# Decayed attention with two expert layers: Lambda spread by a product, query decay by scans, and chunk 0's values issued right behind its scores

## The edit

Lambda is loaded as one row of 8 numbers on ScalarE's queue instead of a load onto 128 partitions at the head of the queue that loads queries and keys. A product of a row of ones with it puts the 8 values on all partitions, and two more, one for each half of the partitions, put the values of the head pairs there; VectorE copies the 12 columns out. The query decay table is made by four VectorE scans (a running product started at 1.0) instead of 8 products, one per head, and a ScalarE copy. Chunk 0's scores go by halves of heads (0 to 3, 4 to 7) into four banks, two for each half, so that masks and values go in the order of heads. TensorE's order becomes three warming products, the spread of Lambda, five warming products, scores of chunk 0, values and update of chunk 0, scores of chunks 1 and 2. The states of chunks 0 and 1 swap banks, with a wait for the low part of chunk 0's output ahead of chunk 1's update. The tile of ones is made by GpSimd instead of VectorE.

```diff
--- before.py
+++ after.py
@@ -30,8 +30,7 @@
 WSEM = 4
 WLOAD = 64
 ORDER = (0, 1, 4, 5, 2, 3, 6, 7)
-BY_PARITY = (0, 4, 2, 6, 1, 5, 3, 7)
-WARM = (7, 1)
+WARM = (3, 5)
 E = 8
 FE = 1024
 FC2 = FE // P
@@ -116,9 +115,10 @@
         k_dec = place("k_dec", [P, 2, H, D], F32)
         state = place("state", [P, PAIRS, D], F32)
         state_dec = place("state_dec", [P, PAIRS, D], F32)
-        lam_b = place("lam_b", [P, H], F32)
+        lam_1 = place("lam_1", [1, PAIRS, 2], F32)
+        one_row = place("one_row", [1, P], F32)
+        lam_b = place("lam_b", [P, H + PAIRS], F32)
         impulse = place("impulse", [P, P + 1], F32)
-        last_row = place("last_row", [P, D], F32)
         fill = place("fill", [P, (SLOTS + PAD) // P, 2], I32)
         zrow = place("zrow", [1, DM], F32)
         place = Placer(share_off, share_off + SHARE)
@@ -270,6 +270,10 @@
 
             return (4 - 2 * (n % 2)) if n < LEAD else 6
 
+        def first_scores(half):
+
+            return psum[:, 4 - 2 * half:6 - 2 * half, 0:2 * P]
+
         def out_of(b):
 
             return psum[:, b:b + 2, 0:2 * P]
@@ -280,7 +284,7 @@
                 return psum[:, score_bank(n), 0:PAIRS * D]
             if isinstance(n, int) and n == LEAD - 2:
                 return psum[:, score_bank(n):score_bank(n) + 2, 0:2 * D]
-            at = out_bank(n) + 1 if isinstance(n, int) else 7
+            at = out_bank(1 - n) + 1 if isinstance(n, int) and n < 2 else 7
             return psum[:, at, 2 * P:2 * P + PAIRS * D]
 
         def by_halves(x):
@@ -309,9 +313,11 @@
         s_imp = sem("impulse_made")
         s_ones = sem("ones_made")
         s_mask = sem("decay_mask_of_head_made")
-        s_qp = sem("query_decay_spread")
+        s_lam = sem("lambda_loaded")
+        s_spread = sem("lambda_spread")
+        s_one = sem("row_of_ones_made")
+        s_lamb = sem("lambda_on_all_partitions")
         s_tables = sem("query_decay_ready")
-        s_row = sem("row_select_made")
         s_fill = sem("scratch_filled")
         s_qk = [sem(f"qk_loaded{u}") for u in range(LEAD)]
         s_kv = [sem(f"kv_loaded{u}") for u in range(LEAD)]
@@ -430,7 +436,6 @@
             def load_kv(n, slot):
                 sp.dma_start(kv_of(slot).rearrange("p a b -> p (a b)"), attn_kv[n]).then_inc(s_kv[slot], 16)
 
-            sp.dma_start(lam_b[:], bass.AP(tensor=lam.tensor, offset=0, ap=[[0, P], [1, H]])).then_inc(s_in, 16)
             load_qk(0, 0)
             load_kv(0, 0)
             load_qk(1, 1)
@@ -587,19 +592,16 @@
 
         @block.gpsimd
         def _(pool):
+            nc.gpsimd.memset(ones[:], 1.0).then_inc(s_ones, 1)
             nc.gpsimd.memset(impulse[:], 0.0).then_inc(s_imp, 1)
             nc.gpsimd.memset(ident[:], 0.0).then_inc(s_chain, 1)
             pool.wait_ge(s_imp, 1)
             nc.gpsimd.affine_select(out=impulse[:, 0:P], in_=impulse[:, 0:P], compare_op=ALU.not_equal, fill=1.0, base=1 - P,
                                     pattern=[[1, P]], channel_multiplier=1).then_inc(s_imp, 1)
-            nc.gpsimd.memset(last_row[:], 0.0).then_inc(s_row, 1)
             nc.gpsimd.memset(before[:], 1.0).then_inc(s_chain, 1)
             pool.wait_ge(s_chain, 2)
             nc.gpsimd.affine_select(out=ident[:], in_=ident[:], compare_op=ALU.not_equal, fill=1.0, base=0,
                                     pattern=[[-1, P]], channel_multiplier=1).then_inc(s_chain, 1)
-            pool.wait_ge(s_row, 1)
-            nc.gpsimd.affine_select(out=last_row[:], in_=last_row[:], compare_op=ALU.not_equal, fill=1.0, base=1 - P,
-                                    pattern=[[0, D]], channel_multiplier=1).then_inc(s_row, 1)
             nc.gpsimd.affine_select(out=before[:], in_=before[:], compare_op=ALU.is_gt, fill=0.0, base=0,
                                     pattern=[[1, P]], channel_multiplier=-1).then_inc(s_chain, 1)
             pool.wait_ge(s_chain, 4)
@@ -637,7 +639,7 @@
             pool.sem_inc(s_qd, 1)
             pool.sem_inc(s_sd, 1)
             decay_k(0, 0, 0, 16)
-            pool.wait_ge(s_tables, 1)
+            pool.wait_ge(s_tables, PAIRS)
             for n in range(1, LEAD):
                 decay_q(n, n % 2, n, 16)
                 decay_k(n, n % 2, n, 16)
@@ -804,13 +806,12 @@
 
         @block.scalar
         def _(act):
+            act.dma_start(lam_1[:].rearrange("p a t -> p (a t)"), lam.rearrange("(o h) -> o h", o=1)).then_inc(s_lam, 16)
             act.sem_inc(s_up, 2)
             act.sem_inc(s_o, 2)
             act.sem_inc(s_el, 2 * FC2)
             for half in range(2):
                 act.sem_inc(s_el2[half], FC2)
-            act.wait_ge(s_qp, 1)
-            nc.scalar.activation(q_decay[:].rearrange("p a n -> p (a n)"), bank(0), ACT.Copy).then_inc(s_tables, 1)
             act.sem_inc(s_eh, 4 * FC2)
             act.sem_inc(s_ids, 16 * (PRE - 1))
             act.sem_inc(s_ids2, 16 * (PRE - 1))
@@ -832,7 +833,7 @@
                 nc.scalar.activation(by_bank(wo_hi[:, r, :]), in_rows(dense_raw(f, 1)), ACT.Copy).then_inc(s_woh, 1)
 
             for n in range(LEAD - 2):
-                attn(n, out_bank(n), shared=True)
+                attn(n, out_bank(n))
             act.wait_ge(s_wi0, WLOAD - 16)
             act.sem_inc(s_wd[0], WLOAD - 16)
             split_in(0, 0, 0, False)
@@ -1013,23 +1014,41 @@
             dve.sem_inc(s_xl, 2)
             dve.sem_inc(s_y, 2)
 
-            nc.vector.memset(ones[:], 1.0).then_inc(s_ones, 1)
+            nc.vector.memset(one_row[:], 1.0).then_inc(s_one, 1)
             nc.vector.memset(seen[:], 0.0).then_inc(s_rt, 1)
             nc.vector.memset(ohc[:], 0.0).then_inc(s_rt, 1)
             dve.sem_inc(s_st, 1)
             dve.wait_ge(s_imp, 2)
-            dve.wait_ge(s_in, 16)
-            for h in BY_PARITY:
+            dve.wait_ge(s_spread, 1)
+            nc.vector.tensor_copy(lam_b[:], bank(0)[:, 0:H + PAIRS]).then_inc(s_lamb, 1)
+            dve.wait_ge(s_lamb, 1)
+            for h in range(H):
                 nc.vector.tensor_tensor_scan(decay_mask[:, h, :], lam_b[:, h:h + 1].broadcast_to([P, P + 1]), impulse[:], 0.0,
                                              ALU.mult, ALU.add).then_inc(s_mask, 1)
             SETUP = 3
 
-            def scale(n, u, b, masks=False):
+            def first_scale():
+
+                dve.wait_ge(s_o, 1)
+                for half in range(2):
+                    heads = slice(half * H2, (half + 1) * H2)
+                    dve.wait_ge(s_mask, (half + 1) * H2)
+                    dve.wait_ge(s_sc, half + 1)
+                    nc.vector.tensor_tensor(probs[:, 0, heads, :].rearrange("p (a t) i -> p t a i", t=2),
+                                            first_scores(half).rearrange("p t (a i) -> p t a i", a=2),
+                                            decay_mask[:, heads, 0:P].rearrange("p (a t) i -> p t a i", t=2), ALU.mult
+                                            ).then_inc(s_pr, 1)
+
+            def query_decay():
+
+                for a in range(PAIRS):
+                    nc.vector.tensor_tensor_scan(q_decay[:, a, :], lam_b[:, H + a:H + a + 1].broadcast_to([P, P]),
+                                                 impulse[:, P:P + 1].broadcast_to([P, P]), 1.0, ALU.mult, ALU.add).then_inc(s_tables, 1)
+
+            def scale(n, u, b):
 
                 dve.wait_ge(s_o, n + 1)
                 for half in range(2):
-                    if masks:
-                        dve.wait_ge(s_mask, (half + 1) * H2)
                     dve.wait_ge(s_sc, 2 * n + (half + 1))
                     nc.vector.tensor_tensor(probs[:, u, half::2, :],
                                             bank(b + half).rearrange("p (h i) -> p h i", h=4),
@@ -1065,7 +1084,8 @@
                     new_state(n, sb_, reset=reset)
                 chunk_lo(n, b)
 
-            scale(0, 0, score_bank(0), masks=True)
+            first_scale()
+            query_decay()
             new_state(0, state_of(0), first=True)
             scale(1, 1, score_bank(1))
             chunk_lo(0, out_bank(0))
@@ -1101,7 +1121,7 @@
             def biases():
 
                 dve.wait_ge(s_const, 3)
-                dve.wait_ge(s_in, 48 + LOADS)
+                dve.wait_ge(s_in, 32 + LOADS)
                 nc.vector.tensor_copy(mod_f[:], mod_i[:].rearrange("p (t two) -> p t two", two=2)[:, :, 0]).then_inc(s_rt, 1)
                 dve.wait_ge(s_rt, SETUP + 1)
                 for m in range(2):
@@ -1435,9 +1455,12 @@
                 pe.sem_inc(s_pass, 1)
                 for h in range(H):
                     rows = slice((h % 2) * D, (h % 2 + 1) * D)
-                    mm = nc.tensor.matmul(psum[:, b + h % 2, (h // 2) * P:(h // 2 + 1) * P], qk_of(slot)[rows, 1, h // 2, :],
+                    at = psum[:, b + h % 2, (h // 2) * P:(h // 2 + 1) * P]
+                    if isinstance(n, int) and n == 0:
+                        at = first_scores(h // H2)[:, h % 2, (h // 2 % 2) * P:(h // 2 % 2 + 1) * P]
```

(28 more changed lines are left out.)

## The program it belongs to

```python
def _attn_ref(q, k, v, lam):
    B, H, S, D = q.shape                      # 2, 8, 768, 64
    block = 64
    rel = pos[:, None] - pos[None, :]
    Dmask = np.where(rel >= 0, lam[:, None, None] ** rel[None, :, :], 0.0)
    lam_pow = lam[:, None, None] ** (pos[None, :, None] + 1)
    lam_block = lam ** block
    for b in range(nb):
        qb, kb, vb = (q[:, :, sl], k[:, :, sl], v[:, :, sl])
        intra = np.einsum('bhic,bhjc->bhij', qb, kb) * Dmask[None]
        intra = np.einsum('bhij,bhjd->bhid', intra, vb)
        inter = np.einsum('bhid,bhde->bhie', qb * lam_pow[None], kv_state)
        out[:, :, sl] = intra + inter
        kb_dec = kb * lam[:, None, None] ** (block - 1 - pos[None, :, None])
        kv_state = lam_block[None, :, None, None] * kv_state + np.einsum('bhsd,bhse->bhde', kb_dec, vb)

def reference(**kwargs):
    attn_out = _attn_ref(**attn_kwargs)
    x = np.ascontiguousarray(attn_out.transpose(0, 2, 1, 3)).reshape(B * S, H * D)
    x = _moe_ref(x=x, **moe_kwargs)           # leaky ReLU layer, 1536 x 512 by 512 x 2048 and back
    return _moe2_ref(x=x, **moe2_kwargs)      # top-1 of 8 experts, 512 x 1024 and back, ReLU
```

## Baseline

| what | value |
|---|---|
| time, median of 3 runs | 479.05 us (478.84 to 481.32) |
| profiled execution, its own time | 479.49 us |
| span of the profile | 477.7 us |
| TensorE matmul busy | 469.6 us (98%), 3104 instructions |
| VectorE / ScalarE / GpSimd busy | 193.4 / 168.0 / 207.1 us |
| chain that ended last | PE 96%, DVE 1%, DMA 1%, issue 1% |
| traffic | 52.66 MB, mean 110 GB/s |

### Profiler output for the unedited kernel

One profiled execution on the slowest core, in us unless ns is written; L12 is line 12 of the kernel. 1 busy time (PEld: TensorE's weight loads), 2 busy tenths in 40 slices (PEclk: granted clock), 3 DMA queues, 4 the chain that ended last, 5 costly groups with the idle time before them and its releaser, 6 DMA issues.

```text
span 477.7 us, 8784 instructions
## 1 busy us (share of the span) xinstructions
PE 469.6 (98%) x3104; PEld 392.2 (82%) x3105; DVE 193.4 (40%) x420; ACT 168.0 (35%) x288; POOL 207.1 (43%) x214
## 2 busy tenths in 40 slices
PE   7999999999999999999999999999999999999996
PEld 5877878887877888887788888889999899999964
DVE  3753333333354622222463256666731355131212
ACT  1343334233254344443543456642111343111110
POOL 4894565544425445655444566623112325030102
PEclk9999999999999999999999999999999999999999
DMA  7884543432012170000570000122116977711101
GB/s 297 289 286 145 176 162 115 153 105 50 1 27 63 59 292 0 0 0 1 132 310 1 0 0 1 44 80 55 28 62 202 305 260 261 268 54 34 44 2 45
DMA packets 31325, 52.66 MB, mean 110 GB/s; under 512 B 8976, under 2 KB 19344, under 8 KB 31297
## 3 DMA queue, kind: packets, MB, share of 16 engines
q1 hardware_dynamic: 25952, 45.24, 28.8%
q0 software_dynamic: 2624, 7.03, 4.3%
q10 hardware_dynamic: 2720, 0.02, 0.3%
HBM read 45.88 MB, written 6.60 MB: 110 GB/s over the span
## 4 chain that ended last, share of the span: by engine, by line
PE 96%; DVE 1%; DMA 1%; issue 1%; ACT 0%; POOL 0%; SPq 0%; POOLq 0%; ACTq 0%
PE psum L1534 10%; PE psum L1542 9%; PE psum L1536 9%; PE psum L1535 9%; PE psum L1544 9%; PE psum L1543 9%; PE psum L1611 5%; PE psum L1613 5%; PE psum L1612 5%; PE psum L1627 5%; PE psum L1629 5%; PE psum L1628 5%; PE psum L1438 3%; PE psum L1472 2%; PE psum L1746 1%; PE psum L1463 1%
## 5 line engine op out<-in xcount | busy, mean ns | idle before, releaser
L648 POOL TENSOR_TENSOR wi_lo<-wd_raw,wi_hi 128x512 fp32r<-128x512 f32 x48 | 62.6, 1304 | 127.6 <-ACT wi_hi L827 126.9
L1534 PE MATMUL psum<-xT,wi_lo 128*128 128x512 f32 x192 | 76.6, 399 | 0.0
L1542 PE MATMUL psum<-act_lo,wo_hi 128*128 128x512 f32 x192 | 75.5, 393 | 0.2 <-DVE act_lo L1098 0.2
L1536 PE MATMUL psum<-xT,wi_hi 128*128 128x512 f32 x192 | 74.9, 390 | 0.0
L1544 PE MATMUL psum<-act_hi,wo_hi 128*128 128x512 f32 x192 | 74.8, 389 | 0.0
L1535 PE MATMUL psum<-xT,wi_hi 128*128 128x512 f32 x192 | 74.8, 389 | 0.0
L1543 PE MATMUL psum<-act_hi,wo_lo 128*128 128x512 f32 x192 | 74.8, 389 | 0.0
L1095 DVE SCALAR_TENSOR_TENSOR act_f<-psum,act_f 128x512 f32<-128x512 f32 x48 | 33.1, 689 | 87.3 <-ACT act_f L848 87.0
L653 POOL TENSOR_TENSOR wo_lo<-wd_raw,wo_hi 128x512 fp32r<-128x512 f32 x48 | 61.9, 1289 | 4.1 <-ACT wo_hi L832 4.1
L848 ACT ACTIVATE act_f<-psum 128x512 f32<-128x512 f32 x48 | 28.6, 597 | 90.1 <-PE psum L1536 90.1
L1611 PE MATMUL psum<-xe_lo,we_hi 128*128 128x256 f32 x192 | 54.5, 284 | 0.0
(11 more groups left out here) (216 smaller groups left out, 740.2 us busy)
## 6 DMA issues: line engine op xcount, KB each, us to landing
we_raw<-w_exp SPq DMA_DIRECT2D x40, 512.0 KB, 5.0
qk_in<-attn_qk SPq DMA_DIRECT2D x10, 512.0 KB, 4.5
kv_in<-attn_kv SPq DMA_DIRECT2D x10, 512.0 KB, 4.0
wd_raw<-w_dense SPq DMA_DIRECT2D x16, 256.0 KB, 3.3
x_d<-x_r SPq DMA_DIRECT2D x12, 256.0 KB, 3.7
wd_raw<-w_dense SPq DMA_DIRECT2D x16, 128.0 KB, 3.0
wd_raw<-w_dense SPq DMA_DIRECT2D x32, 64.0 KB, 2.7
qk_more<-attn_qk SPq DMA_DIRECT2D x2, 512.0 KB, 5.1
```

The source lines that it names most:

```text
L648: nc.gpsimd.tensor_tensor(wi_lo[:, r, :], dense_raw(f, 0), wi_hi[:, r, :].bitcast(F32), ALU.subtract).then_inc(s_wil, 1)
L1534: nc.tensor.matmul(h, w_lo, hi, start=(c == 0), stop=False)
L1536: mm = nc.tensor.matmul(h, w_hi, hi, start=False, stop=(c == DC - 1))
L1542: nc.tensor.matmul(bank(ACC + c), hi, act_lo[:, r, :], start=first, stop=False)
```

## On the chip

Change in run time: -0.44%.

| | before | after |
|---|---|---|
| time, median | 478.94 us (6 runs, 478.77 to 481.32) | 477.09 us (6 runs, 476.82 to 477.64) |
| ratio after / before | | 0.9956, 95% interval 0.9938 to 0.9974 |
| profiled execution, its own time | 479.49 us | 477.12 us |
| span of the profile | 477.7 us | 475.4 us |
| TensorE matmul busy | 469.6 us | 468.6 us |

The change makes the kernel 1.85 us faster, clear of noise. The two profiled executions lie 2.3 us apart, of which 1.77 us are there when the dense products start; the other half microsecond lies later, where nothing was changed, and is no more than two executions of one kernel differ.

The account below looks back on a forecast made before the run. TensorE, holding 96% of the chain that ended last, was taken to set the time. Chunk 2's scores ending 2.2 us earlier gave 479.05 - 2.2 = 476.9 us, range 475.8 to 478.5.

Parts of the forecast that it names:

- the lead-in: The first four attention chunks, behind which TensorE runs almost without gaps; the change was worth what it moves their end.
- the spread products: 16 TensorE instructions spreading the query decay, 10.10 to about 11.0 us; removing them was to save 0.9 us.
- filling TensorE's gap: Short spread and five warming products fill the 1.0 us gap (4.53 to 5.57); full rate some 2 us earlier.
- part of chunk 0's scores would gain too: First scores on TensorE, 2.08 us before, were to run from 5.4 to 7.1 us, partly helped by the earlier full rate.
- the scores of chunks 1 and 2: On TensorE after chunk 0's values and state update: 1.16 us each, from 9.1 to about 11.4 us.
- Lambda lands near 3.1 us: One short row on another queue lands near 3.1 instead of 3.8 us; scans (2.65 us) start at about 3.8.
- the query decay by scans: Four VectorE scans of 0.33 us from 8.0 end at 9.3; GpSimd's decayed queries ready at 10.6 against 13.18 before.
- 2.2 us would be saved by the end of chunk 2's scores: Chunk 2's scores on TensorE were to end at about 11.4 instead of 13.62 us, 2.2 us earlier.

## Afterwards

### Why the prediction was nearly right

The main cause: from 5.6 us on TensorE is busy almost without a gap and its row of entries is the time, so the kernel became faster by what left this row. From the first scores to the first state share the row takes 5.98 us instead of 7.98. Two things carry this:

- The products that spread the query decay, 0.92 us, are gone. With them alone replaced by VectorE scans (and ScalarE's table loaded early) the dense products started 1.04 us earlier and the kernel took 478.31 us instead of 479.07, ratio 0.9980 with interval 0.9968 to 0.9991.
- Chunk 1's scores run at TensorE's full rate, 1.00 instead of 1.98 us from their start to the next entry, because the full rate came earlier. With nine warming products up front instead of seven there and one between the scores, nothing else changed, they took 1.09, the dense products started 0.85 us earlier, and the time was 478.14 instead of 478.98. This second cause rests more on the traces than on the times, as its ratio, 0.9990, has an interval (0.9975 to 1.0006) that holds 1.

By the start of the dense products the two give 1.04 and 0.85 us, and the whole change 1.77. By the medians they give 0.76 and 0.84 of 1.85 us; by the ratios 1.0 and 0.5 of 2.1. The warming product between the scores, 0.54 us, left the row too, but new waits took as much: 0.58 us for chunk 1's queries and keys in the kernel with nine warming products, 0.55 for the masked scores in the changed one. No run has Lambda's load on the other queue alone, so what it brings by itself stays open; with it chunk 1's queries and keys land at 7.6 instead of 8.1 us, and the two kernels with this load and TensorE's old order don't wait for them.

Point by point:

- That the lead-in sets the gain one for one: right. The dense products start at 20.92 instead of 22.69, 1.77 us earlier, and the median fell by 1.85.
- That the spread products are worth 0.9 us: right, 0.92 in the row.
- That filling TensorE's gap brings the full rate some 2 us earlier, so that chunk 1's scores take 1.2 instead of 2.0 us: right for this term. The full rate was there at 7.8 us instead of 10.1, and these scores took 1.16 us. Over all traces, one execution of each kernel, it came at about 9.8, 10.1 and 12 us where TensorE idled some 1.05 us ahead of the first scores, and in the four kernels that idled at most 0.19 us there, by 8.2 us in two and at about 8.3 and 9.5 us in two, so the direction holds and the size of 2 us is in part this execution's luck. The changed kernel with only two warming products behind the spread of Lambda instead of five, which left TensorE idle for 0.72 us behind the first scores, shows the reverse: half rate until past 11 us, first state share 1.1 us later, 477.81 us. The Trainium skill (TensorE: Matmul & The Clock Gate, section "Part 1: The HAM clock gate") says the clock gate has two levels only, 1.2 and 2.4 GHz. The trace agrees by durations: warming products of 512 columns start 0.43 us apart, which is 1.2 columns a nanosecond, and dense products of 512 columns 0.23 us apart, which is 2.2; the scores' instructions start 0.125 us apart before the rise and 0.068 after it. The granted clock in the profile reads 1.00 even in the first 8 us, so it would not have shown this.
- That part of chunk 0's scores would gain too, ending at 7.1: wrong. They took 2.08 us as before and ended at 7.6. This is the mis-sized term; with it the update of chunk 0 ended at 9.57 and not 9.1. That the sum still came within 0.2 us is luck in part: the scores of chunks 1 and 2, counted with 1.16 us each, overlap where they follow each other and took 2.06 us together (9.57 to 11.63) instead of 2.32, which gave 0.26 of the 0.47 us back.
- That one warming product no longer stands in the row was not counted by name. It is 0.54 us, and about pays for the new waits: 0.20 ahead of the first values and 0.35 within them.
- That Lambda lands near 3.1 us and the scans start at 3.8 as before: the product that reads it began at 2.50 already, 0.6 us earlier than thought, and the scans at 3.73, since two small products and a copy stand between. The chain was right in its sum, not in its parts.
- That the query decay by scans doesn't hold anything back: right. GpSimd's first decayed queries started at 9.82 instead of 11.91, 2.1 us earlier where 2.5 were said, and TensorE never waited for them.
- That 2.2 us would be saved by the end of chunk 2's scores: 1.99 were, and 0.22 of them went again up to the dense products, where the last state share took 0.98 instead of 0.67 us. Why its second half started late the trace does not show.

Values right behind their scores, which the change puts first to the eye, are worth little by themselves: all of the change in the old order and the old banks, with ScalarE's table loaded early, took 477.24 us against 477.09, both at 0.9956 of the kernel before. Without the early load it took 477.44 us, ratio 0.9975, and its dense products started 0.70 us later than the changed kernel's. So what order and banks bring is, as far as these runs show, mostly that the table load stays early (2.06 us instead of 11.11); the two were not run apart. A few tenths either way can't be told apart from these runs, because executions of one kernel differ by more (476.23 to 478.63 in eight runs of that one).

### To carry to other kernels

Where one engine's row is the time, list its row start to start before and after, and price a change by the entries that leave it; a reorder that only moves entries is worth the waits it removes, here nearly nothing. In the first ten microseconds the price of an entry depends on the rate at which it runs, so keep TensorE busy without a gap ahead of the real work, and don't drop warming work because data has landed earlier. When a ScalarE activation is removed, look where the table load went; if it stands behind a wait, a copy of a few numbers at the start brings it forward (0.85 and 1.43 us in the two kernels here that have one).

### What the runs showed of the hardware

- The moment at which TensorE goes to full rate differs between executions with the same work before it. With an identical program on TensorE the 32 score instructions of chunks 0 and 1 took 3.42 us once and 3.97 once, the full rate coming at about 8.3 and 9.5 us. The kernel before and the one with nothing but the query decay made by scans have the same row up to 10.1 us; one was at full rate from there, the other at 12 us, and its first values took 1.97 instead of 1.04 us. That is a good part of a microsecond from one execution to the next and may be part of the spread of the kernel before (478.07 to 480.96 in 29 runs); this wasn't tested. The Trainium skill (TensorE: Matmul & The Clock Gate, section "Part 1: The HAM clock gate") calls the number of slow products at the start "run-variable", and the runs agree.
- In two kernels, the one with scans alone and the one with all of the change but order and banks, taking out the first activation moved ScalarE's table load of 1.28 us from 1.21 us, where it was free, to 13.25 and 11.11 us, behind the next activation's wait for the state, where it delayed the dense products. In the changed kernel, which took out the same activation, it stood at 2.06 us. In all eight traces the load is ahead of the wait (0.85 to 2.06 us) where the program has one wait before the first activation, and behind it where it has two; that the number of waits decides was not tested by itself. The Trainium skill (ScalarE: Activation LUTs, section "What ACT_TABLE_LOAD costs") states about 1283 ns for the load, and the trace agrees with 1.28 us.
- One row of 32 bytes on ScalarE's queue was in use 1.64 us after its issue (0.86 to 2.50); the load of the same 8 numbers onto 128 partitions took 2.9 us, and as it stood at the head of the queue, the next load of queries waited for chunk 0's landing until 5.45 us instead of 4.04.
